# The second layer's up product over seven half-size products instead of eight, on two token tiles at a time

### What does this kernel compute?

```python
kv = np.einsum('bhsd,bhse->bhde', k, v)
out = np.einsum('bhsd,bhde->bhse', q, kv)
rms = np.sqrt(np.mean(out * out, axis=-1, keepdims=True) + 1e-06)
x = (out / rms * g_norm)                    # to (2304, 512)
h = x @ w_in                                # (512, 2048)
x = (h * np.tanh(np.log1p(np.exp(h)))) @ w_out   # (2048, 512)
h = x @ w2_in                               # (512, 1024)
e = np.exp(h - h.max(-1, keepdims=True))
solu = h * e / (e.sum(-1, keepdims=True) + 1e-09)
mu = solu.mean(-1, keepdims=True)
var = ((solu - mu) ** 2).mean(-1, keepdims=True)
return ((solu - mu) / np.sqrt(var + 1e-06) * g_ln) @ w2_out   # (1024, 512)
```

### What does the change do?

The second layer takes two tiles of 128 tokens (a pair) at a time, with tokens, inner dimension and columns of `w2_in` each cut in halves. Seven products `Q1` to `Q7` of 128 tokens, 256 inner elements and 512 columns take the place of eight (Strassen's scheme in Winograd's form). Their operands are X, w2_in and sums of their parts:

- Weights: DMA brings four raw quarters; ScalarE and VectorE form four sums and seven splits during steps 6 to 13 of the last block. GpSimd has no part in it.
- Tokens: for each pair VectorE forms four sums of 128x256 in place, and both engines make seven high and seven low parts (`xc_first`, `xc_second`).
- Results: two of the seven products are added in PSUM onto banks that hold others. ScalarE copies three banks to SBUF (`keep_q1`, `keep_q5`, `keep_v`), VectorE adds up the four quarters of h in SBUF, and `row_max`, the exponential and the SoLU product read h there.
- Layer norm: the gain is multiplied into `w2_out` when it is split, centring moves to ScalarE, and squares are taken of the centred row.
- Order: TensorE takes Q1, Q5, turn, Q2, Q3, turn, Q6, Q7, Q4, down2, down2 for a pair, with all seven of the first pair ahead of the last `down`.

`turn` has still one pair of banks. `e3` and `lnv` have two buffers each.

```diff
 UW = len(ORDER) - U2
...
+Q1, Q5, Q2, Q3, Q6, Q7, Q4 = range(7)
+TOKENS_AT = [0, 6, 1, 4, 3, 5, 2]
+BANK_OF = [0, 1, 3, 1, 0, 2, 3]
+ONTO = [False, False, False, True, True, False, False]
+
+
+W2_ORDER = [Q1, Q5, Q3, Q7, Q6, Q2, Q4]
+W2_READY = {Q1: 1, Q5: 3, Q3: 5, Q7: 6, Q6: 8, Q2: 9, Q4: 11}
+W2_RAW_AT = {Q1: 0, Q5: 0, Q3: 2, Q7: 1, Q6: 0, Q2: 3, Q4: 3}
+W2_QUARTERS = [(0, 0), (0, 1), (1, 1), (1, 0)]
 RMS_EPS = 1e-6
...
-            for u in range(UW, len(ORDER)):
+            for u in (UW, UW + 1):
+                load_unit(u)
+            for n, (k, f) in enumerate(W2_QUARTERS):
+                sp.wait_ge(acc_done, NS - NJ + 2 * n + 2)
+                sp.dma_start(w2raw[n][:, :, :], w2_in.rearrange("p (c f) -> p c f", c=KC)[:, 2 * k:2 * k + 2,
+                             f * HF:(f + 1) * HF]).then_inc(w2raw_in[n], 16)
+            for u in range(UW + 2, len(ORDER)):
...
-            def up2(t, n, first):
-
-                pe.wait_ge(xt_lo_done, t + 1)
...
-                        nc.tensor.matmul(dst, xt_hi[n][:, c, :], w2in_hi[:, w], start=(c == 0), stop=False)
-                        nc.tensor.matmul(dst, xt_hi[n][:, c, :], w2in_lo[:, w], start=False, stop=False)
-                        last = nc.tensor.matmul(dst, xt_lo[n][:, c, :], w2in_hi[:, w], start=False,
-                                                stop=(c == KC - 1))
-                last.then_inc(h3_done, 1)
+            def up2(i, q):
+
+                n = i % 2
+                if q == Q1:
+                    pe.wait_ge(xcv_done, 8 * (i + 1))
+                    if i == 0:
+                        pe.wait_ge(g_done, NS)
+                    else:
+                        pe.wait_ge(sv_done, i)
+                elif q == Q5 and i > 0:
+                    pe.wait_ge(c12_done, i)
+                elif q == Q2 and i > 0:
+                    pe.wait_ge(c21_done, i)
+                elif q == Q3:
+                    pe.wait_ge(s5_done, i + 1)
+                elif q == Q6:
+                    pe.wait_ge(s1_done, i + 1)
+                elif q == Q7 and i > 0:
+                    pe.wait_ge(r_done, i)
+                elif q == Q4:
+                    pe.wait_ge(c11_done, i + 1)
+                if i == 0:
+                    pe.wait_ge(w2v_done, W2_READY[q])
+                dst = bank[:, BANK_OF[q], :]
+                for c in range(2):
+                    x_hi, x_lo = xc_hi[n][:, TOKENS_AT[q], c, :], xc_lo[n][:, TOKENS_AT[q], c, :]
+                    f, l = c == 0 and not ONTO[q], c == 1 and q not in (Q1, Q5)
+                    nc.tensor.matmul(dst, x_hi, w2_hi[q][:, c, :], start=f, stop=False, skip_group_check=True)
+                    nc.tensor.matmul(dst, x_hi, w2_lo[q][:, c, :], start=False, stop=False, skip_group_check=True)
+                    last = nc.tensor.matmul(dst, x_lo, w2_hi[q][:, c, :], start=False, stop=l, skip_group_check=True)
+                last.then_inc(q_done, 1)
 
...
+            for q in range(7):
+                up2(0, q)
             down(NS - 1)
-            up2(1, 1, True)
-            turn(0, 0, True)
-            up2(2, 0, False)
-            down2(0, 0, True)
-            turn(1, 1, False)
-            up2(3, 1, False)
-            turn(2, 0, False)
-            down2(1, 1, True)
...
+            for i in range(1, NP2):
+                t = 2 * i - 2
+                up2(i, Q1)
+                up2(i, Q5)
+                turn(t, 0, i == 1)
+                up2(i, Q2)
+                up2(i, Q3)
+                turn(t + 1, 1, False)
+                up2(i, Q6)
+                up2(i, Q7)
+                up2(i, Q4)
+                down2(t, 0, i == 1)
+                if i < NP2 - 1:
+                    down2(t + 1, 1, i == 1)
+            down2(NT - 3, 1, False, range(NC2 // 2))
+            turn(NT - 2, 0, False)
+            down2(NT - 3, 1, False, range(NC2 // 2, NC2))
             turn(NT - 1, 1, False)
-            down2(NT - 2, 0, False, range(NC2 // 2, NC2))
+            down2(NT - 2, 0, False)
             down2(NT - 1, 1, False)
...
+            def w2_split(q):
+                if q == Q1:
+                    act.wait_ge(w2raw_in[0], 16)
...
+                    act.wait_ge(h_done, NS - NJ + 14)
+                nc.scalar.activation(w2_hi[q][:, :, :], w2raw[W2_RAW_AT[q]][:, :, :], ACT.Copy).then_inc(w2h_done, 1)
+
+            def xc_first(i):
+                n, t = i % 2, 2 * i
+                if i == 0:
+                    act.wait_ge(acc_done, NS - 9)
+                    act.wait_ge(x2v_done, 2 * (NB - 1))
+                elif i == 1:
+                    act.wait_ge(h_done, NS)
+                else:
+                    act.wait_ge(q_done, 7 * (i - 1))
+                if t * P == BLOCKS[-1][0]:
+                    act.wait_ge(x2v_done, 2 * NB)
+                nc.scalar.activation(xc_hi[n][:, 0:2, :, :].rearrange("p s c q -> p (s c) q"), X[:, :, bass.ts(t, P)],
+                                     ACT.Copy).then_inc(xch_done, 1)
+                nc.scalar.activation(xc_hi[n][:, 2, :, :], X[:, 2:4, bass.ts(t + 1, P)], ACT.Copy).then_inc(xch_done, 1)
...
+            def xc_second(i):
+                n, t = i % 2, 2 * i
+                act.wait_ge(xcv_done, 8 * i + 6)
+                for a in range(2):
+                    nc.scalar.activation(xc_hi[n][:, 3 + 2 * a:5 + 2 * a, :, :].rearrange("p s c q -> p (s c) q"),
+                                         X[:, :, bass.ts(t + a, P)], ACT.Copy).then_inc(xch_done, 1)
...
+            def keep_q1(i):
+                act.wait_ge(q_done, 7 * i + Q1 + 1)
...
+                nc.scalar.activation(h2[0][:, 0:HF], bank[:, BANK_OF[Q1], :], ACT.Copy).then_inc(s1_done, 1)
...
+            def keep_v(i):
+                act.wait_ge(q_done, 7 * i + Q6 + 1)
...
+                nc.scalar.activation(v2[:, :], bank[:, BANK_OF[Q6], :], ACT.Copy).then_inc(sv_done, 1)
...
+            def soft(t, n):
+                act.wait_ge(max_done, t + 1)
...
+                nc.scalar.activation(e3[n][:, :], h2[n][:, :], ACT.Exp, bias=tiny[:, n, 0:1],
+                                     accum_out=tiny[:, n, 1:2]).then_inc(e3_done, 1)
...
+            def centre(t, n):
+                act.wait_ge(mu_done, t + 1)
+                nc.scalar.activation(lnv[n][:, :], lnv[n][:, :], ACT.Identity, bias=tiny[:, n, 5:6]).then_inc(ln_done, 1)
...
+                act.wait_ge(ln_done, t + 1)
...
+                j = s - (NS - NJ)
+                if j == 6:
+                    w2_split(Q1)
+                elif j == 8:
+                    w2_split(Q5)
+                elif j == 9:
+                    w2_split(Q3)
+                    w2_split(Q7)
+                elif j == 10:
+                    w2_split(Q6)
+                elif j == 11:
+                    w2_split(Q2)
+                elif j == 12:
+                    xc_first(0)
+                elif j == 13:
+                    w2_split(Q4)
+                elif j == 14:
+                    xc_second(0)
             gate(NS - 1)
...
-            xt_part(1, 1, True)
             nc.scalar.preload_act_table_set("natural_log_exp_and_others")
+            xc_first(1)
             w2_part(0)
+            xc_second(1)
+            keep_q1(0)
+            keep_q5(0)
             w2_part(1)
-            soft(0, 0, True)
+            keep_v(0)
+            soft(0, 0)
+            w2_part(2)
             keep_acc(NB - 1)
-            xt_part(2, 0)
-            w2_part(2)
+            soft(1, 1)
+            centre(0, 0)
+            keep_q1(1)
+            centre(1, 1)
+            keep_q5(1)
...
-                soft(t, n)
...
-                lt_part(t - 1, 1 - n)
-                variance(t, n)
-                keep_y(t - 2, n)
+            xc_first(2)
+            soft(2, 0)
+            xc_second(2)
+            soft(3, 1)
+            centre(2, 0)
+            centre(3, 1)
+            keep_y(0, 0, True)
+            variance(2, 0)
+            variance(3, 1)
+            xc_first(3)
+            for i in range(2, NP2):
...
+                t = 2 * i
+                keep_y(t - 3, 1, i == 2)
+                keep_q1(i)
+                keep_q5(i)
+                lt_part(t - 2, 0)
+                if i < NP2 - 1:
+                    xc_second(i + 1)
+                lt_part(t - 1, 1)
+                keep_v(i)
+                soft(t, 0)
+                soft(t + 1, 1)
+                centre(t, 0)
+                centre(t + 1, 1)
+                keep_y(t - 2, 0)
+                variance(t, 0)
+                if i == NP2 - 1:
+                    lt_part(NT - 2, 0)
+                variance(t + 1, 1)
+                if i + 2 < NP2:
+                    xc_first(i + 2)
+            keep_y(NT - 3, 1)
...
+            def w2_lo_part(q):
+                dve.wait_ge(w2h_done, W2_ORDER.index(q) + 1)
+                vec.tensor_tensor(w2_lo[q][:, :, :], w2raw[W2_RAW_AT[q]][:, :, :], w2_hi[q][:, :, :], ALU.subtract
+                                  ).then_inc(w2v_done, 1)
...
```

(127 more changed lines are left out.)

358 lines of the change are left out of this document (173 added, 185 removed).

### Where does the old version spend its time?

The page is one execution under the profiler, slowest core; times in us unless marked ns, Lnnn a source line. Parts: engine busy times, 40 slices in busy tenths (PEclk is TensorE's granted clock), DMA queues, the critical chain, the costliest instruction groups (busy, mean ns, idle before and its releaser), DMA issues.

```text
span 667.1 us, 8560 instructions
## 1 busy us (share of the span) xinstructions
PE 655.2 (98%) x3480; PEld 552.2 (83%) x3480; DVE 248.3 (37%) x488; ACT 241.6 (36%) x439; POOL 16.4 (2%) x17
## 2 busy tenths in 40 slices
PE   6999999999999999999999999999999999999998
PEld 5887888888888899888888888888788888888886
DVE  0797333241111311411114113127764645546452
ACT  1687444322222322322222222245553544435342
POOL 0000000000000000000000008000000000000000
PEclk9999999999999999999999999999999999999999
DMA  8952323200000000000000003101000000000001
GB/s 335 421 227 72 118 95 95 63 1 0 1 0 1 1 1 1 2 0 1 0 1 0 1 1 126 32 0 64 17 16 32 17 31 17 31 18 17 31 17 47
DMA packets 9397, 32.58 MB, mean 49 GB/s; under 512 B 1168, under 2 KB 1296, under 8 KB 8848
## 3 DMA queue, kind: packets, MB, share of 16 engines
q1 hardware_dynamic: 9360, 32.05, 13.3%
HBM read 27.33 MB, written 4.72 MB: 48 GB/s over the span
## 4 chain that ended last, share of the span: by engine, by line
PE 94%; DVE 3%; DMA 1%; issue 0%; ACT 0%; SPq 0%; DVEq 0%
PE bank L288 25%; PE bank L289 24%; PE bank L290 24%; PE bank L416 4%; PE bank L415 4%; PE bank L414 4%; PE bank L319 2%; PE bank L429 2%; PE bank L305 2%; DMA qs<-qt 1%; PE bank L329 1%; DVE xs_lo L673 0%; DVE solu L781 0%; DVE w2out_lo L822 0%; SPq L228 0%
## 5 line engine op out<-in xcount | busy, mean ns | idle before, releaser
L726 DVE TENSOR_TENSOR g_lo<-gb,g_hi 128x512 fp32r<-128x512 f32 (+1 forms) x80 | 54.5, 681 | 274.3 <-ACT g_hi L508 274.3
L501 ACT ACTIVATE gb<-bank 128x512 f32<-128x512 f32 (+1 forms) x80 | 44.4, 555 | 272.0 <-PE bank L290 272.0
L288 PE MATMUL bank<-xs_hi,win_hi 128*128 128x512 f32 (+1 forms) x320 | 118.5, 370 | 0.2
L288 PE MATMUL bank<-g_hi,wout_hi 128*128 128x512 f32 (+1 forms) x320 | 117.8, 368 | 0.0
L290 PE MATMUL bank<-xs_hi,win_lo 128*128 128x512 f32 (+1 forms) x320 | 117.8, 368 | 0.0
L289 PE MATMUL bank<-xs_lo,win_hi 128*128 128x512 f32 (+1 forms) x320 | 117.8, 368 | 0.0
L290 PE MATMUL bank<-g_hi,wout_lo 128*128 128x512 f32 (+1 forms) x320 | 117.7, 368 | 0.0
L289 PE MATMUL bank<-g_lo,wout_hi 128*128 128x512 f32 (+1 forms) x320 | 117.7, 368 | 0.0
L288 PEld LDWEIGHTS bank<-xs_hi,win_hi 128*128 128x128 f32 x320 | 60.3, 188 | 11.5 <-DVE xs_lo L673 1.5
L288 PEld LDWEIGHTS bank<-g_hi,wout_hi 128*128 128x128 f32 x320 | 60.4, 189 | 10.3 <-issue 0.3
L290 PEld LDWEIGHTS bank<-g_hi,wout_lo 128*128 128x128 f32 x320 | 60.3, 189 | 10.1
(11 more groups left out here) (69 smaller groups left out, 657.9 us busy)
## 6 DMA issues: line engine op xcount, KB each, us to landing
stage<-w_in SPq DMA_DIRECT2D x12, 512.0 KB, 3.6
stage<-w_out SPq DMA_DIRECT2D x12, 512.0 KB, 3.6
kvt<-kv_pairs SPq DMA_DIRECT2D x8, 640.0 KB, 11.0
qs<-qt SPq DMA_DIRECT2D x4, 1152.0 KB, 9.1
out<-ot SPq DMA_DIRECT2D x18, 256.0 KB, 2.0
kvt<-kv_pairs SPq DMA_DIRECT2D x8, 512.0 KB, 11.8
gl<-g_ln SPq DMA_DIRECT2D x1, 512.0 KB, 4.9
ident<-ident_in SPq DMA_DIRECT2D x1, 64.0 KB, 9.9
```

What stands on the lines that cost most here:

```text
L288: nc.tensor.matmul(dst, w_hi, x_hi, start=start, stop=False)
L501: nc.scalar.activation(gb[s % 2][:, 0:n], h_ps[s % 4][:, 0:n], ACT.Mish).then_inc(g_done, 1)
L726: vec.tensor_tensor(g_lo[s % 2][:, 0:n], gb[s % 2][:, 0:n], g_hi[s % 2][:, 0:n], ALU.subtract).then_inc(glo_done, 1)
```

### How fast was the old version?

| | before |
|---|---|
| median of 3 runs | 668.41 us (668.14 to 668.68) |
| the profiled execution: own time, span | 668.91 us, 667.1 us |
| TensorE busy | 655.2 us, 98% of the span |
| TensorE weight loads busy | 552.2 us, 83% |
| VectorE busy | 248.3 us, 37% |
| ScalarE busy | 241.6 us, 36% |
| GpSimd busy | 16.4 us, 2% |
| TensorE in the chain that ended last | 94% |
| granted TensorE clock, mean | 0.999 |

### What was predicted before the run?

The prediction took TensorE to bound the second layer: 668.4 us less 12.3 us of matmuls plus 10.3 us given back in waits makes 666.4 us, range 661.5 to 671.5.

### Did it help?

Run time stayed within half a per cent, down by 0.30%.

| | before | after |
|---|---|---|
| median of 7 runs | 668.41 us (667.88 to 669.43) | 666.48 us (665.96 to 667.34) |
| ratio after/before, 95% interval | | 0.9970 (0.9959 to 0.9982) |
| span of the profiled execution | 667.1 us | 664.7 us |
| TensorE busy | 655.2 us | 645.4 us |
| VectorE busy | 248.3 us | 291.2 us |

The kernel is 1.9 us faster, 0.3%. The last row is taken from the starts of the two instructions (447.74 to 663.96 us before, 447.25 to 661.51 us after); the other 0.4 us or so between the two spans stand ahead of the second layer.

What follows compares the result with a forecast made beforehand.

Steps and rivals of the forecast that it cites:

- The matmul term: Second layer, TensorE: 54 up matmuls fewer at 0.227 us each, 12.3 us, all on the path.
- The steady pairs fit: Second layer, steady pairs: ScalarE and VectorE's estimated 22.0 us just fit beside TensorE's 22.2 us.
- the engines' loop: Second layer, a pair's chain of work through ScalarE and VectorE: estimated at 22.0 us.
- The prediction's strongest way to a slower kernel: Engines' loop 23 us instead of 22, last seven pairs 0.8 us more each, 672 us; slower overall had chance 0.32.
- The passes: Per pair: some seven extra 512-column VectorE passes, four short sums, three ScalarE copies; about 0.6 to 0.68 us per 512 columns.
- What the hand-over gives back: Between the layers: first pairs find ScalarE and VectorE late; with the last turn, waits give back 10.3 us.
- first pair, Q3 waits for the copy of Q5: Second layer, first pair: Q3 waits for the copy of Q5, 1.6 us.
- first turn waits for the centring: Second layer, first turn: waits for a SoLU behind the first layer's last copies, 1.9 us.
- second turn waits for the low part: Second layer, the turn after the first: costs 0.5 us, no cause named.
- third pair, up to its second turn: Second layer, third pair: its turn waits for two variances in series, 5.6 us.
- last turn: End of the second layer: the last turn costs 0.7 us.
- The first layer's last block takes the weight sums without a stall: First layer's last block: its step is 5.45 us, the added work at most about 4 us, so no stall.

### Why was the prediction right, and where its terms were off?

The prediction was 666.4 us, faster by 2.0 us; measured were 666.48 us against 668.41, ratio 0.9970. The main cause of so small a gain: the change takes 54 matmuls of 0.227 us off TensorE, 12.3 us, and the start of the second layer, where ScalarE and VectorE are behind, gives 11.2 us back, nearly all of it in the first three pairs, in waits of TensorE and in a lowered clock.

A pair is two tiles of 128 tokens, Q1 to Q7 are its seven products, and a turn is the transposes of one tile; the copy of Q5 is what Q3 has to wait for before it may add onto that bank.

**The matmul term (12.3 us) was right.** TensorE is busy all the time in the steady pairs, which fell from 23.56 to 22.22 us, 12.1 us for nine of them. With one product put back in all pairs but the first the kernel took 675.53 us, 9.05 more. The third pair's wait shrank by its share, 1.36 us; the seven other pairs make 9.5, and 0.4 us of that did not show.

**The steady pairs fit, but by more than I wrote.** The prediction put the engines' loop at 22.0 us beside TensorE's 22.2. With three more ScalarE copies of 1.45 us a pair the pairs took 22.55 us, so the loop is about 21.1 us: the slack is 1.1 us, not 0.2. So the term was 0.9 us too high, without harm to the sum, since TensorE's 22.2 us are the longer either way. The prediction's strongest way to a slower kernel, a loop of 23 us and 672 us, was thus far off. The passes were miscounted too. Those that it names come to some 6.2 us more a pair on VectorE and 1.8 on ScalarE; the traces show 3.6 (12.84 to 16.47 us) and 4.5 (10.25 to 14.75), since centring, 1.16 us a tile, moves from VectorE to ScalarE.

**What the hand-over gives back was forecast wait by wait.** The prediction gave its five prices without a row or a working, so how it came by them is not on record. What TensorE lost at each place, from start to start in the trace:

| place | forecast us | measured us |
|---|---|---|
| first pair, Q3 waits for the copy of Q5 | 1.6 | 1.7 |
| first turn waits for the centring | 1.9 | 2.0 |
| second turn waits for the low part | 0.5 | 1.0 |
| third pair, up to its second turn | 5.6 | 5.1 |
| third pair, low clock behind that turn | none | 1.1 |
| last turn | 0.7 | 0.3 |
| sum | 10.3 | 11.2 |

A measured figure is the time between two starts less the same distance undisturbed; the third pair's turns, for one, lie 8.70 us apart and not 3.63. The sum is 0.9 us over the forecast, and the forecast missed one more term that happens to balance it: the kernel before had lost 1.2 us, counted in the same way, at a wait for the transposed low part (1.04 us idle at 468.88 us), which is gone. With the 12.1 us that nine pairs measure, 12.1 + 1.2 - 11.2 = 2.1 us, beside 1.96 us between the second layers of the two traces and 1.93 between the medians. The total was met to 0.1 us partly by luck: the low clock (1.1 us) and the second turn's other 0.5 us were missing on one side, the wait of the kernel before (1.2 us) on the other, and two of the five prices were 0.4 and 0.5 us too high.

**The cause of the third pair's loss was named rightly, its place not quite.** The prediction had the pair's turn wait 5.6 us for two variances in series. The variances are the cause, but what they hold back on ScalarE is the copy of Q5, and so TensorE stands 3.95 us ahead of Q3. With the variances one pair later and the old order at the end the wait was 0.74 us, the clock stayed up, and the kernel took 662.96 us, 3.5 less. A first form of that edit gained nothing, 666.46 us: it had also put an output copy ahead of a transposed part at the end, and the last turn waited 2.68 us with a low clock behind it. ScalarE's timeline of the changed kernel shows the queue:

```profile
489.40 0.67 ACT L684 ACTIVATE ot<-bank,rstd 128x512 f32<-128x512 f32 x1
489.97 1.05 ACT L672 ACTIVATE e<-lnv 128x1024 f32<-128x1024 f32 x1
...
491.58 1.04 ACT L672 ACTIVATE e<-lnv 128x1024 f32<-128x1024 f32 x1
...
494.57 0.58 ACT L632 ACTIVATE h<-bank 128x512 f32<-128x512 f32 x1
495.05 0.59 ACT L638 ACTIVATE h<-bank 128x512 f32<-128x512 f32 x1
```

Q5 had been done by 489.5 us. Ahead of its copy (L638) stood the two variances (a square, L672, and two short steps each, 489.97 to 493.18), a split, an output copy and the copy of Q1 (L632), and TensorE went on at 495.69.

**The clock was not in the prediction.** Behind 3.95 us without work TensorE's granted clock was 0.50 for some 3 us. With the wait filled by 18 needless matmuls it stayed at 1.00, and the stretch behind was 1.05 us shorter; the median was 665.74 us, 0.7 less, with intervals that overlap. Where no other wait hid it a fall cost more: with the first pair's copies moved ahead of the next split alone, the clock fell behind the first turn, the two turns of that pair lay 6.16 us apart and not 4.63, and the median stayed at 666.50 us; with that wait filled too it was 664.89. The Trainium skill, page "TensorE: Matmul & The Clock Gate", section "Part 1: The HAM clock gate", knows these two levels, says that idleness brings the lower, and that the moment at which the level changes varies from run to run. The rows agree: behind a wait of 2.02 us at the first turn the clock fell in one kernel's profiled run and stayed up in another's. The six times of the first spread over 3.2 us, the two with a mean clock of 0.997 at 663.89 and 664.68 us, the four with 0.995 at 666.48 and above.

**The first layer's last block takes the weight sums without a stall,** as forecast: from 360 to 440 us TensorE is busy 80.00 of 80.00 us before and after, while VectorE's busy time goes from 17.42 to 29.42 us. It was read from the traces, not tried by a run.

**What was left on the table.** Two changes of order and no other work, the first pair's copies of Q1 and Q5 ahead of the next split and the variances one pair later, gave 661.18 us, ratio 0.9888 (0.9874 to 0.9902). Another order in the hand-over gained nothing: with VectorE's SoLU product ahead of its copies of the first layer's result the first turn waited 0.93 us instead of 2.02, but the next product then waited 2.14 us, the third pair's Q3 4.31 us, and the kernel took 666.24 us. Whether a split of the work over the engines could remove those waits stays open.

### What carries over to other kernels?

When work is taken off the engine that bounds a kernel, count the steady loop and then walk the first two or three turns of the loop, each engine's queue in its order: here the steady loop gave 12.3 us, and the start of the stage with the last turn took 11.2. A task that nobody needs soon (here the variance, needed only when the tile is scaled at the end) belongs behind the copies that free a bank or feed the bounding engine; that move, and the copies of Q1 and Q5 ahead of a split that nobody needs yet, were worth 5.3 us together, more than the change itself. Look for the new wait one step behind each one that is removed, and for the clock behind every long wait: both moves looked worthless by the time of their first run, and the traces showed why.

### What did the runs show of the hardware?

- Behind an idle time of 3.95 us the granted clock fell to 0.50, and so it did behind 2.59 and 2.68 us in other runs. Behind 2.02 us it fell in one run and not in another, behind 2.14, 2.13 and 1.84 us it stayed at 1.00. With idle times of 4.31 and 5.41 us it fell while TensorE still stood idle, and was low for some 7 us and not 3. A fall with nothing to hide it cost 1.5 us. At the low level the starts of 512-column matmuls are 0.43 us apart, at the high one 0.227.
- Before the change GpSimd split the weights in the first layer's last block. VectorE's `g_lo`, 0.69 us alone, took up to 2.90 us beside it:

```profile
402.95 2.40 POOL L273 TENSOR_TENSOR w2in_lo<-stage,w2in_hi 128x1024 fp32r<-128x1024 f32 x1
403.00 2.90 DVE L726 TENSOR_TENSOR g_lo<-gb,g_hi 128x512 fp32r<-128x512 f32 x1 [4.75 <-ACT g_hi L508]
```

  In the changed kernel, with GpSimd idle, seven such operations from 397 to 430 us took 692 or 693 ns. It moved no time here, since TensorE stayed busy. The Trainium skill, page "SBUF — State Buffer", section "SBUF: two separate sides", says that a VectorE operation with two SBUF inputs and a GpSimd operation that reads SBUF exclude each other; the trace agrees, 2.90 us being nearly the sum of the GpSimd operation's 2.40, which began 0.05 us earlier, and VectorE's own 0.69.
